# Loads moved to GpSimd's queue, and a half tile finished one step later

**Profiler page.** How to read it: one execution, slowest core, us unless ns; L and a number is a source line. 1 busy time by engine, 2 the same in 40 slices (tenths; PEclk the granted TensorE clock), 3 DMA queues, 4 the chain that set the end, 5 groups by cost and what they waited for, 6 DMA issues and landing times. The chain is left out here.

```text
span 893.6 us, 15633 instructions
## 1 busy us (share of the span) xinstructions
PE 855.7 (96%) x5888; PEld 678.6 (76%) x5888; DVE 438.4 (49%) x496; ACT 355.0 (40%) x671; POOL 297.0 (33%) x208
## 2 busy tenths in 40 slices
PE   4799999999999999999989999999999999999998
PEld 3566666676666776666657999999999999999997
DVE  5787777777877777877616112212112212212111
ACT  4666666666665666665514321111111111111110
POOL 3685676555775555770027530000000000000000
PEclk9999999999999999999999999999999999999999
DMA  6888888878778888885568000000000000001001
GB/s 229 218 229 235 220 212 234 232 224 244 212 214 236 228 231 221 226 214 153 128 168 302 1 1 36 1 1 36 1 1 35 0 0 35 0 0 35 1 1 36
DMA packets 47746, 112.31 MB, mean 126 GB/s; under 512 B 10336, under 2 KB 14432, under 8 KB 47712
## 3 DMA queue, kind: packets, MB, share of 16 engines
q1 hardware_dynamic: 34464, 73.30, 30.2%
q10 hardware_dynamic: 13248, 38.54, 15.3%
HBM read 50.46 MB, written 4.72 MB: 62 GB/s over the span
## 5 line engine op out<-in xcount | busy, mean ns | idle before, releaser
L541 DVE TENSOR_REDUCE neg_max<-trio 128x1 f32<-128x1152 f32 x144 | 194.7, 1352 | 80.0 <-PE trio L310 79.8
L855 DVE SCALAR_TENSOR_TENSOR hT<-trio,hT 128x384 fp32r<-128x384 f32 x96 | 53.5, 557 | 274.4 <-ACT hT L799 274.4
L428 ACT ACTIVATE probs<-trio,neg_max 128x1152 f32<-128x1152 f32 x144 | 175.5, 1219 | 26.1 <-DVE stage L551 16.7
L712 PE MATMUL trio<-w_hi,hT 128*128 128x512 f32 x576 | 179.1, 392 | 0.0
L799 ACT ACTIVATE hT<-trio 128x384 fp32r<-128x384 f32 x96 | 47.3, 492 | 306.2 <-PE trio L701 306.2
L349 PE MATMUL solo<-pT,v_keysA 128*64 128x256 f32 x576 | 160.4, 390 | 1.2 <-DMA pT<-stage 1.2
L349 PE MATMUL solo<-pT,v_keysB 128*64 128x256 f32 x576 | 160.4, 390 | 0.0
L551 DVE STREAM_TRANSPOSE stage<-probs 128x768 f32<-128x768 f32 x144 | 139.6, 969 | 16.2 <-ACT probs L428 13.2
L701 PE MATMUL trio<-uT_hi,w_hi 128*128 128x384 f32 x384 | 131.0, 341 | 0.0
L701 PE MATMUL trio<-uT_lo,w_hi 128*128 128x384 f32 x384 | 129.5, 337 | 0.0
L701 PE MATMUL trio<-uT_hi,w_lo 128*128 128x384 f32 x384 | 128.8, 335 | 0.0
(11 more groups left out here) (84 smaller groups left out, 1301.7 us busy)
## 6 DMA issues: line engine op xcount, KB each, us to landing
pT<-stage SPq DMA_DIRECT2D x256, 120.0 KB, 2.4
pT<-stage SPq DMA_DIRECT2D x256, 96.0 KB, 4.3
w_raw<-in_moe_w_ch_dram SPq DMA_DIRECT2D x16, 512.0 KB, 9.7
q_rawA<-in_q_dram ACTq DMA_DIRECT2D x14, 576.0 KB, 4.7
q_rawB<-in_q_dram ACTq DMA_DIRECT2D x14, 576.0 KB, 5.5
k_rawA<-in_k_dram ACTq DMA_DIRECT2D x16, 384.0 KB, 5.9
k_rawB<-in_k_dram ACTq DMA_DIRECT2D x16, 384.0 KB, 6.3
v_keysA<-in_v_dram ACTq DMA_DIRECT2D x16, 288.0 KB, 2.9
```

The costliest lines, as they stand in the source:

```text
L428: nc.scalar.activation(probs[(p + t) % 2][:, :].rearrange("p (c n) -> p c n", c=3), score_banks(p, t), ACT.Exp, bias=neg_max[:, t:t + 1], ...
L541: nc.vector.tensor_reduce(neg_max[:, t:t + 1], score_banks(p, t), XY, ALU.max, negate=True).then_inc(max_ready, 1)
L712: mm = pe.matmul(ps_acc[:, n, :], hT[:, a, f % 2, n * P:(n + 1) * P], w2[b][:, f, :], start=(f == 0 and e == 0), stop=(f == NF - 1 and e = ...
L855: nc.vector.scalar_tensor_tensor(out=hT[:, 1, f % 2, :], in0=ps_h[:, f % 2, 0:C3], scalar=0.0, in1=hT[:, 0, f % 2, :].bitcast(F32), op0=AL ...
```

**Starting point.**

| | before |
|---|---|
| time, median of 3 | 895.72 us |
| profiled execution | 895.45 us (span 893.6 us) |
| TensorE busy, span | 855.7 us (96%) |
| VectorE, ScalarE, GpSimd busy | 438.4, 355.0, 297.0 us |
| 100 to 400 us (attention): TensorE busy per 100 us | 96.86, 96.34, 96.69 us |
| same: share of the DMA engines' time | 0.85, 0.83, 0.86 |
| q1 (SyncE's queue), q10 (ScalarE's): share of 16 engines' span | 30.2%, 15.3% |

**Computes.**

```python
# q, k, v: (4, 8, 1152, 64); U (576, 32), V (32, 576), w_ch1 (512, 2048), w_ch2 (2048, 512), all float32
q_pool = q.reshape(B, H, S // 2, 2, D).mean(axis=3)              # 576 queries
scores = (1 / sqrt(D)) * q_pool @ k.transpose(0, 1, 3, 2)
attn = exp(scores - max); attn = attn / (sum(attn) + 1e-9)
x = (attn @ v).transpose(0, 2, 1, 3).reshape(B, 576, 512)
u = x + (x.transpose(0, 2, 1) @ U @ V).transpose(0, 2, 1)
out = u + relu(u @ w_ch1) @ w_ch2
```

**Modification.** All loads of k and q beyond the first ones, and all loads of v, are issued by GpSimd, in its own queue and between its cuts of keys and queries; the first k and q get semaphores of their own. The mid tile's halves of a pair are turned and scaled in the following step 0, one step later than before: TensorE's turning behind the second tile's scores, ScalarE's scaling between the exponential and the copy of the transposes; the copy of step 8 no longer waits for them.

```diff
...
             ps_scores = [trio[n][:, :, 0:C3] for n in range(2)]
             ps_out, ps_probs, ps_halves = solo[0], solo[1][:, 0:C3], solo[1][:, C3:BANK]
+            k_first, q_first = [sem(f"k_first{x}") for x in "AB"], [sem(f"q_first{x}") for x in "AB"]
             k_in = [sem(f"k_in{x}") for x in "AB"]
             v_in = [[sem(f"v_in{x}{p}") for p in range(2)] for x in "AB"]
             q_in = [sem(f"q_in{x}") for x in "AB"]
...
             TURN_AT = 8
             ROUTES = [(0, 0), (2, 2), (1, 1), (3, 3), (0, 1), (2, 3), (1, 0), (3, 2),
                       (0, 2), (2, 0), (1, 3), (3, 1), (0, 3), (2, 1), (1, 2), (3, 0)]
-            LOADS_AT = {3: "qA", 4: "qB", 5: "kA", 6: "kB", 8: "v"}
-            FIRST_LOADS_AT = {0: "next k", 2: "v", 5: "qA", 6: "qB", 8: "k"}
             MID = NQT - 1
             def tiles(i, t):
...
             def _(sp):
                 def load_q(x, j):
                     sp.dma_start(q_raw[x][:, :, :], q[bass.ds(j + PAIRS * x, 1)].rearrange("o d e s -> (o d) e s")
-                                 ).then_inc(q_in[x], 16)
+                                 ).then_inc(q_first[x], 16)
                 def move(i, p, w):
...
                                         base=0, pattern=[[-1, P]], channel_multiplier=1).then_inc(ident_set, 1)
                 nc.gpsimd.memset(oT[:, SQ:SQ + HALF], 0.0).then_inc(zeros_set, 1)
-                pool.wait_ge(q_in[1], 16)
+                pool.wait_ge(q_first[1], 16)
                 nc.gpsimd.tensor_tensor(q_sum[1][:, :], q_raw[1][:, 0, :], q_raw[1][:, 1, :], ALU.add
                                         ).then_inc(q_added[1], 1)
                 def cut_keys(x, j, p):
-                    pool.wait_ge(k_in[x], 16 * (j + 1))
+                    pool.wait_ge(k_in[x], 16 * j)
                     nc.gpsimd.tensor_tensor(kT[x][p][0][:, :], k_raw[x][:, :], ones[:, :].broadcast_to([P, 2 * C3]), ALU.mult
                                             ).then_inc(k_hi[x], 1)
                     pool.wait_ge(k_hi[x], j + 1)
                     nc.gpsimd.tensor_tensor(kT[x][p][1][:, :], k_raw[x][:, :], kT[x][p][0][:, :].bitcast(F32),
                                             ALU.subtract).then_inc(k_cut[x], 1)
+                def load_k(x, j):
+                    pool.dma_start(k_raw[x][:, :], k[bass.ds(j + PAIRS * x, 1)].rearrange("o d s -> (o d) s")
+                                   ).then_inc(k_in[x], 16)
+
+                def load_q(x, j):
+                    pool.dma_start(q_raw[x][:, :, :], q[bass.ds(j + PAIRS * x, 1)].rearrange("o d e s -> (o d) e s")
+                                   ).then_inc(q_in[x], 16)
+
+                def load_v(x, j, p):
+                    pool.dma_start(v_keys[x][p][:, :, :], vf[bass.ds(j + PAIRS * x, 1)].rearrange("o p t d -> (o p) t d")
+                                   ).then_inc(v_in[x][p], 16)
+
                 def add_queries(x, j):
-                    pool.wait_ge(q_in[x], 16 * (j + 1))
+                    if isinstance(j, int) and j == 1:
+                        pool.wait_ge(q_first[x], 32)
+                    else:
+                        pool.wait_ge(q_in[x], 16 * (j - 1))
                     nc.gpsimd.tensor_tensor(q_sum[x][:, :], q_raw[x][:, 0, :], q_raw[x][:, 1, :], ALU.add
                                             ).then_inc(q_added[x], 1)
...
                     nc.gpsimd.tensor_tensor(qT[x][p][1][:, at], q_sum[x][:, :], qT[x][p][0][:, at].bitcast(F32),
                                             ALU.subtract).then_inc(q_cut[x], 1)
+                for x in range(2):
+                    pool.wait_ge(k_cut[x], 1)
+                    load_k(x, 1)
+                for x in range(2):
+                    load_v(x, 0, 0)
+
                 def pair(m, p, first, last):
                     i = 2 * m + p
+                    more = not (isinstance(i, int) and i >= PAIRS - 2)
                     if last:
                         return
                     if first:
                         pool.wait_ge(q_cut[1], 1)
-                        pool.wait_ge(k_cut[1], 1)
                     else:
                         pool.wait_ge(scores_full, tiles(i, 0))
                         pool.wait_ge(q_cut[1], i + 1)
...
                     for x in range(2):
                         cut_keys(x, i + 1, 1 - p)
                         pool.wait_ge(k_cut[x], i + 2)
+                        if more:
+                            pool.wait_ge(q_added[x], i + 2)
+                            load_q(x, i + 2)
                     for x in range(2):
                         cut_queries(x, i + 1, 1 - p)
+                        if more:
+                            load_k(x, i + 2)
+                    if not (isinstance(i, int) and i == 0):
+                        pool.wait_ge(out_full, 2 * i)
+                    for x in range(2):
+                        load_v(x, i + 1, 1 - p)
                 each_pair(pool, pair)
...
                         mm = pe.transpose(ps_out[:, g * P:(g + 1) * P], oT[:, g * P:(g + 1) * P], ident[:, :])
                     mm.then_inc(x_turned, 1)
-                def turn_halves(i):
-
+                def turn_halves(i, last=False):
+
+                    if not last:
+                        pe.wait_ge(pT_done, tiles(i + 2, 0))
                     for x in range(2):
                         at = MIX * P - x * HALF
                         mm = pe.matmul(ps_halves[:, x * D:(x + 1) * D], oT[:, at:at + P],
...
                         ahead = (i, p, t + 1) if t < MID else (i + 1, 1 - p, 0)
                         if not (last and t == MID):
                             scores(*ahead, begin=first and t < MID)
+                        if t == 0 and not first and not (isinstance(i, int) and i == 1):
+                            turn_halves(i - 2)
                         if t in VALUES_AT and not first:
                             values(m - 1 + p, 1 - p, *VALUES_AT[t])
                         if t == TURN_AT and not first:
                             turn_out(i - 1)
                         turn_probs(i, p, t, first)
-                        if t == TURN_AT and not first:
-                            turn_halves(i - 1)
                 each_pair(pe, pair)
                 pe.wait_ge(u_in, 16)
                 pe.wait_ge(probs_done, NQT * PAIRS)
                 last = (PAIRS // 2 - 1, 1)
+                turn_halves(PAIRS - 2)
                 values(*last, *VALUES_AT[0])
                 for t in range(0, 2):
                     mix_low(pe, 0, t)
...
                     values(*last, *VALUES_AT[step])
                 pe.wait_ge(x_ready, PAIRS - 1)
                 turn_out(PAIRS - 1)
-                turn_halves(PAIRS - 1)
+                turn_halves(PAIRS - 1, last=True)
             @block.scalar
             def _(act):
...
                     act.wait_ge(probs_turned, tiles(i, t) + 1)
                     if t in (0, 4) and not first:
                         act.wait_ge(early_used, 2 * i - 1 + t // 4)
-                    if t == TURN_AT and not first:
-                        act.wait_ge(x_halves, i)
                     to, from_ = turned(t)
                     nc.scalar.activation(to, from_, ACT.Copy).then_inc(pT_done, 1)
...
                 def load_k(x, j):
                     act.dma_start(k_raw[x][:, :], k[bass.ds(j + PAIRS * x, 1)].rearrange("o d s -> (o d) s")
-                                  ).then_inc(k_in[x], 16)
-
-                def load_q(x, j):
-                    act.dma_start(q_raw[x][:, :, :], q[bass.ds(j + PAIRS * x, 1)].rearrange("o d e s -> (o d) e s")
-                                  ).then_inc(q_in[x], 16)
-
-                def load_v(x, j, p):
-                    act.dma_start(v_keys[x][p][:, :, :], vf[bass.ds(j + PAIRS * x, 1)].rearrange("o p t d -> (o p) t d")
-                                  ).then_inc(v_in[x][p], 16)
+                                  ).then_inc(k_first[x], 16)
                 for x in range(2):
                     load_k(x, 0)
...
                     act.wait_ge(q_added[x], 1)
                     nc.scalar.activation(qT[x][0][0][:, at], q_sum[x][:, :], ACT.Copy, scale=SCALE
                                          ).then_inc(q_hi[x], 1)
-                    act.wait_ge(k_in[x], 16)
+                    act.wait_ge(k_first[x], 16)
                     nc.scalar.activation(kT[x][0][0][:, :], k_raw[x][:, :], ACT.Copy).then_inc(k_hi[x], 1)
-                for x in range(2):
-                    load_v(x, 0, 0)
-                def loads(what, i, p):
-
-                    for x in range(2):
-                        if what == "next k":
-                            act.wait_ge(k_cut[x], i + 1)
-                            load_k(x, i + 1)
-                        if what in ("q" + "AB"[x], "q"):
-                            act.wait_ge(q_added[x], i + 2)
-                            load_q(x, i + 2)
-                        if what in ("k" + "AB"[x], "k"):
```

(19 more changed lines are left out.)

**Effect.** New time over old: 1.040, so slower.

The changed kernel takes 932.52 us (median of 4 runs, 928.25 to 935.68) against 895.86 us of the kernel before (median of 4): 1.040 times as long (95% interval 1.0373 to 1.0427), 36.7 us more. The profiled execution took 928.25 us, its span is 926.4 us against 893.6 us.

A forecast was written before the change was run, and what follows sets the result against it. The prediction took TensorE to bound the attention stage. Removing about 0.57 us of its 0.63 us wait at 14 pair boundaries gave 8 us, with nothing from the q and k loads: 888 us, range 883 to 897.

The forecast's parts named there:

- TensorE as the bound, one wait per pair: Attention stage: TensorE busy about 96.5 of every 100 us, idle nearly all one wait per pair for ScalarE's exponential, 0.63 us.
- The gain of 0.57 us at each boundary: Boundary of two pairs: the exponential starts 1.4 us earlier, removing 0.57 of TensorE's 0.63 us wait; 14 boundaries, 8 us.
- GpSimd has room for six issues: GpSimd in each pair: idles 9.62 us, so six issues of up to 1.5 us fit and its cuts arrive in time.
- The q and k loads leave ScalarE where TensorE does not wait for it; they give nothing: ScalarE in the attention: moving the q and k loads off it neither gains nor costs time.
- The way to the other side: Costlier GpSimd issues, or loads delaying staged-probability transfers: TensorE waits a microsecond more per pair than saved, about 905 us; slower 0.17.

**Why the prediction was wrong.**

**The main cause.** The change was forecast at 888 us and took 932.5. GpSimd issues the loads of q as soon as it has the keys of one head cut: 4.1 and 8.8 us after SyncE has begun to transfer the staged probabilities of steps 4 to 8, where ScalarE issued them 10.7 and 14.0 us after. The 576 KB of each load then share full DMA engines with these transfers, which TensorE's next values need. From 100 to 400 us TensorE waited 19.5 us for them, in 11 waits of up to 2.7 us, and behind four of these its granted clock fell to 0.50, in one for some 6 us. With the loads moved alone the kernel took 932.4 us, with the halves moved alone 893.6 us. Where the loads came early in ScalarE's hardware queue, with nothing else changed from the kernel before, the kernel took 918.3 us and a pair 28.5 us (26.9 before, 28.8 in the change). Where GpSimd's queue was kept and the loads were held to later steps, it took 899.9 us and a pair 26.4 us. With half the bytes of q at the early places it took 889.1 us, without such waits.

**TensorE as the bound, one wait per pair: right.** The prediction saw 0.63 us per pair, at the end of a chain on ScalarE (scalings of the halves and issues of v before the next exponential). With GpSimd's loads held to later steps the waits for ScalarE between 100 and 400 us are gone.

**The gain of 0.57 us at each boundary: right.** With GpSimd's loads held to later steps a pair takes 26.40 instead of 26.94 us: 0.54 us. Moving the halves alone gave 0.26 us (26.68 us).

**GpSimd has room for six issues: right.** An issue took 0.54 to 0.60 us of its time, and in the change it still stood 9.6 us before one pair's loads of v (236.87 us).

**"The q and k loads leave ScalarE where TensorE does not wait for it; they give nothing": the step that failed.** It asked what the issuing engine gains, not when the bytes move. ScalarE's steps for these loads had kept them behind the transfers. The prediction checked only that GpSimd would meet the deadlines of its own cuts. The trace of the kernel before held what was missing: GpSimd's cut of the first head's keys ended at 229.27 us in a pair whose transfers began at 228.59 us, the issues of q came 10.7 and 14.0 us after that beginning, and the DMA engines were busy for 0.85 of the time. Instead of nothing, the moved loads cost 2.37 us per pair (28.77 us in the change, 26.40 us with the same loads issued later).

**The way to the other side was named and mis-sized.** The prediction held that loads moved against the transfers might cost a microsecond more per pair than is saved, 905 us, inside a chance of 0.17 for slower. Its own sum does not give 905: a microsecond at 14 boundaries is about 910 us. The pairs in fact lost 1.83 us each, net of the gain. Of the 28.4 us that 12 pairs take longer than with the later loads, 19.5 us are TensorE's waits and 9.0 us its longer busy time at the lower clock (the stretch of the 12 pairs; span, busy PE, PEld, DVE, ACT, POOL, clock, DMA share, GB/s; the change with its waits, then the later loads):

```profile
PE solo L378 <- DMA pT<-stage: 19.5, 11, 2.7
...
93.93:439.15 345.22, 323.26 (x2798) 223.60 (x2800) 248.00 (x241) 204.28 (x397) 237.74 (x212) 0.97 0.78 207
...
95.46:412.30 316.84, 314.27 (x2798) 218.61 (x2800) 249.93 (x242) 203.71 (x397) 236.17 (x212) 1.00 0.87 228
```

Two thirds of the loss are thus the waits themselves; the clock, which the prediction had no term for, is the rest.

**What the sum did not hold: the gap between the blocks.** 6.4 of the 32.8 us by which the span grew were lost between the attention and the block behind it: ScalarE stood 5.23 instead of 0.71 us, and TensorE's first six products took 4.75 instead of 2.81 us at the lower clock. All three kernels with full loads on GpSimd have it (5.2 to 7.8 us), those without do not (0.3 to 0.7 us). A single software load at the start does not bring it (0.58 us), nor do as many software loads with half the bytes of q (0.29 us). What lengthens it stays open.

The Trainium skill, "DMA: Bandwidth & Descriptors", section "Queues, rings and completion order", says that each DMA engine takes turns between the queues it has work for, packet by packet. The trace agrees as far as it goes: with loads and transfers in flight in two queues the engines were full (shares 0.96 to 1.11 from 216 to 232 us), and a transfer of probabilities took 4.1 us to land in the median of the change against 3.3 us before, at most 7.3 against 6.7 us. No run here shows the order of the packets.

**What to carry to other kernels.**

Before a load changes its queue or its issuer, lay its issue times beside the transfers that something waits for: here the bytes that were in flight together decided, and in the attention the queue mattered little. Odd-looking places of loads between an engine's steps can be what keeps the DMA engines free for a late, needed transfer; an issuer that runs ahead can be held back by a wait on the consumer's progress. A short wait of a dense TensorE costs more than itself where the granted clock falls behind it.

**What the runs showed of the hardware.**

In the change a load of 128 partitions from GpSimd took 0.54 to 0.60 us of that engine's own time (but for one of 0.71 us), against about 0.34 us in ScalarE's queue; halved loads of q in two pieces per partition took 0.75 us. One wait of 2.61 us was followed by about 6 us at half of the full clock; waits of 0.63 us, once per pair in the kernel before, left the granted clock at 1.00 from 40 to 440 us. In the 12 pairs of the change the clock fell at the four longest of the 11 waits (2.10 to 2.72 us) and not at the seven of 0.92 to 1.81 us. Length alone does not decide: with the loads alone on GpSimd a wait of 2.68 us, ending at 232.67 us, left the clock at 1.00, and with ScalarE's loads issued early one of 1.49 us, ending at 374.90 us, was followed by 0.50.
